# Attention scores from split q and k, in a kernel of attention and two dense layers

**Profile.** How to read it: one execution, slowest core, us unless ns; L and a number is a source line. 1 busy time by engine, 2 the same in 40 slices (tenths; PEclk the granted TensorE clock), 3 DMA queues, 4 the chain that set the end, 5 groups by cost and what they waited for, 6 DMA issues and landing times.

```text
span 1011.1 us, 21874 instructions
## 1 busy us (share of the span) xinstructions
PE 967.0 (96%) x8662; PEld 868.3 (86%) x8662; DVE 706.1 (70%) x1632; ACT 442.2 (44%) x1035; POOL 227.0 (22%) x349
## 2 busy tenths in 40 slices
PE   5689999999988999999999999999999999999998
PEld 2246877877878999999999999999999999788886
DVE  7698778776769996987946758787877778512110
ACT  6687788878775111111126642314232233423110
POOL 0023566556468212110010041121111110000000
PEclk9799999999999999999999999999999999999999
DMA  5776364445031022031243212322313117634320
GB/s 154 255 216 180 107 249 143 145 144 158 26 119 60 1 92 66 22 115 64 83 139 106 72 42 82 97 78 59 124 37 113 48 49 253 215 98 152 105 93 31
DMA packets 80756, 110.94 MB, mean 110 GB/s; under 512 B 7696, under 2 KB 49296, under 8 KB 80656
## 3 DMA queue, kind: packets, MB, share of 16 engines
q1 hardware_dynamic: 80656, 109.56, 33.9%
HBM read 67.97 MB, written 41.56 MB: 108 GB/s over the span
## 4 chain that ended last, share of the span: by engine, by line
PE 85%; DVE 9%; issue 2%; POOL 1%; ACT 1%; DMA 1%; SPq 0%; DVEq 0%; POOLq 0%; ACTq 0%
PE bank L1637 44%; PE bank L1673 14%; PE at_score L684 8%; PE bank L1656 8%; PE at_out L708 6%; DVE at_prob L517 4%; PE at_turn_lower L645 2%; PE at_score L261 1%; DVE pb_unit L212 1%; ACT bias_out L238 1%; PE at_score L677 1%; PE pb_acc L261 1%; DVE bias_out L218 1%; DVE t_lo L890 1%; DMA scratch_bias<-bias_out 1%
## 5 line engine op out<-in xcount | busy, mean ns | idle before, releaser
L1637 PE MATMUL bank<-t_hi,u_hi 128*128 128x288 f32 x1176 | 346.4, 295 | 4.2 <-DVE u_v L1310 3.1
L1637 PE MATMUL bank<-t_hi,u_lo 128*128 128x288 f32 x1176 | 346.9, 295 | 0.0
L1637 PE MATMUL bank<-t_lo,u_hi 128*128 128x288 f32 x1176 | 346.6, 295 | 0.0
L1637 PEld LDWEIGHTS bank<-t_hi,u_hi 128*128 128x128 f32 x1176 | 220.9, 188 | 5.7 <-DVE u_v L1310 3.8
L1637 PEld LDWEIGHTS bank<-t_lo,u_hi 128*128 128x128 f32 x1176 | 221.0, 188 | 0.0
L1637 PEld LDWEIGHTS bank<-t_hi,u_lo 128*128 128x128 f32 x1176 | 221.0, 188 | 0.0
L1493 ACT COPY u_p<-bank 128x288 f32<-128x288 f32 x84 | 33.1, 394 | 262.9 <-PE bank L1637 262.9
L517 DVE CUSTOM_DVE_ANT_0 at_prob<-at_score,ai_bias 128x576 f32<-128x576 f32 x128 | 91.7, 754 | 41.2 <-PE at_score L684 41.2
L487 POOL TENSOR_SCALAR at_prob<-at_prob,at_rinv 128x576 f32<-128x576 f32 x128 | 93.9, 746 | 92.5 <-DVE at_rinv L525 92.5
L572 ACT ACTIVATE at_prob<-at_prob,at_low 128x576 f32<-128x576 f32 x128 | 98.3, 772 | 0.0
L708 PE MATMUL at_out<-at_pt,ai_qkv 128*64 128x128 f32 (+1 forms) x1600 | 97.1, 267 | 1.0 <-issue 0.6
(11 more groups left out here) (107 smaller groups left out, 1687.9 us busy)
## 6 DMA issues: line engine op xcount, KB each, us to landing
scratch_g<-u_r SPq DMA_DIRECT2D x24, 576.0 KB, 2.9
g_raw<-scratch_g SPq DMA_DIRECT2D x8, 1536.0 KB, 6.8
scratch_bias<-bias_out SPq DMA_DIRECT2D x36, 295.5 KB, 3.3
ai_qkv<-in_qkv SPq DMA_DIRECT2D x16, 608.0 KB, 5.6
scratch_h<-u_r SPq DMA_DIRECT2D x12, 576.0 KB, 2.9
h_raw<-scratch_h SPq DMA_DIRECT2D x8, 864.0 KB, 4.8
ai_qkv<-in_qkv SPq DMA_DIRECT2D x16, 320.0 KB, 4.9
ai_bias<-scratch_bias SPq DMA_DIRECT2D x16, 288.0 KB, 2.9
```

What stands on the lines that cost most here:

```text
L1637: last = nc.tensor.matmul(to, w[:, weight, kt], t[c][:, act, kt], start=(kt == 0 and s == 0), stop=(kt == 1 and s == 2))
```

**Starting point.**

- time, median of 3 runs: 1013.72 us (1013.58 to 1018.66)
- the profiled execution: 1013.06 us, its span 1011.1 us
- mean granted clock of TensorE: 0.995 of full speed, 1.00 in every stretch of 25 us from 50 us on to 325 us
- busy over the span: TensorE 96%, VectorE 70%, ScalarE 44%, GpSimd 22%
- busy in the 25 us from 225 to 250 us: TensorE 24.25, VectorE 17.47, ScalarE 19.55, GpSimd 15.66 us
- score matmuls (L684): 544 records, first start 92.8 us, last start 294.6 us

**Computes.**

```python
def _attn_ref(q, k, v, w1, b1, w2):          # q, k, v: (4, 8, 576, 64) float32
    scores = np.matmul(q, k.transpose(0, 1, 3, 2)) / np.sqrt(64)
    ...
    h = np.maximum(x @ w1 + b1, 0.0)         # x: from log distances of positions
    scores = scores + (h @ w2).transpose(2, 0, 1)[None]
    scores = scores - np.max(scores, axis=-1, keepdims=True)
    attn = np.exp(scores)
    attn = attn / (np.sum(attn, axis=-1, keepdims=True) + 1e-09)
    return np.matmul(attn, v)

# its result, as x of 2304 tokens x 512, goes through two layers:
h = np.maximum(np.maximum(x @ w1, x @ w2), x @ w3)      # 512 -> 768
x = h @ w_out                                           # 768 -> 512
gate = 1.0 / (1.0 + np.exp(-(x @ w_gate)))              # 512 -> 1536
out = (gate * (x @ w_val)) @ w_out2                     # 1536 -> 512
```

**Change tried.** Each unit from 4 on gets a high part of its q and k, copied by ScalarE into a tensor of the one-pass type (two copies, in the steps eight and seven ahead of the unit's first), and a low part, the difference, made by GpSimd in the place of the q and k that were loaded (four pieces, in the steps seven to four ahead). Its scores are then high times high, high times low and low times high, accumulated in the same banks: twelve one-pass matmuls a step in place of four fp32 matmuls. Units 0 to 3 keep the fp32 matmuls. B is 4.

```diff
+        self.hi = [place(f"ai_hi{i}", [P, self.QK], carried.QK_HI + self.QK * i, F32R) for i in range(2)]
+        self.lo = [place(f"ai_lo{i}", [P, self.QK], carried.QKV[i], F32R) for i in range(self.LOADS)]
+        self.qk_hi, self.qk_lo = sem("qk_hi"), sem("qk_lo")
...
+    first_of = {u: min(s for s in range(NS) if order[s][0] == u) for u in range(UNITS)}
+    PIECES = ((0, S // 2), (S // 2, S), (S, S + (given.QK - S) // 2), (S + (given.QK - S) // 2, given.QK))
...
     # gpsimd, step s, behind norm(s + 1) and add_eps(s + 2)
+            for u in range(B, UNITS):
+                piece = s - first_of[u] + 7
+                if 0 <= piece < 4:
+                    own = slice(*PIECES[piece])
+                    pool.wait_ge(given.qk_hi, 2 * (u - B) + piece // 2 + 1)
+                    nc.gpsimd.tensor_tensor(given.lo[u % given.LOADS][:, own], given.qkv[u % given.LOADS][:, own],
+                                            given.hi[u % 2][:, own].bitcast(F32), ALU.subtract).then_inc(given.qk_lo, 1)
...
     # scalar, step s, behind take_lower(s)
+            for u in range(B, UNITS):
+                if s - first_of[u] in (-8, -7):
+                    own = slice(0, S) if s - first_of[u] == -8 else slice(S, given.QK)
+                    act.wait_ge(loaded[u % given.LOADS], 16 * (u // given.LOADS + 1))
+                    if u >= B + 2:
+                        act.wait_ge(scored, 2 * of_unit(u - 2, True))
+                    nc.scalar.copy(given.hi[u % 2][:, own], given.qkv[u % given.LOADS][:, own]).then_inc(given.qk_hi, 1)
...
     # tensor, scores(s)
+                if u >= B:
+                    if i == 0:
+                        pe.wait_ge(given.qk_lo, 4 * (u - B) + 4)
+                    hi, lo = given.hi[u % 2], given.lo[e]
+                    at = S + FULL * P if i == 0 else S + P * (i - 1)
+                    for half in range(2):
+                        for n, (qx, kx) in enumerate(((hi, hi), (hi, lo), (lo, hi))):
+                            for a in range(2):
+                                last = nc.tensor.matmul(halves[a][:, half], qx[rows[a], at:at + P],
+                                                        kx[rows[a], HALF * half:HALF * half + HALF], start=(n == 0), stop=(n == 2))
+                                if half and n == 2:
+                                    last.then_inc(scored, 1)
+                    return
```

More of the change, by code:

```diff
@@ L783 @@
     XO = 24448
+    QK_HI = 44560
     IDENT = 26752
```

**Forecast.** TensorE was taken to set the 2.98 us attention step, with a VectorE loop nearly as long. 18 us saved, less 7 us at unit starts and 3 us in units summing weights, left 8 us: 1006 us, within 996 to 1015.

**Effect.** Change in run time: +1.9%.

The changed kernel took 1033.39 us (median of 6 runs, 1031.9 to 1034.25), against 1013.65 us for the kernel before (6 runs): a ratio of 1.019, with a 95% interval of 1.0166 to 1.0215. It is 19.7 us slower, and outside the predicted range. The profiled execution took 1033.63 us, its span 1031.8 us.

A forecast was written before the change was run, and what follows sets the result against it.

The forecast's parts named there:

- The wait at unit starts: TensorE, first scores of each unit from 4 on: waits for GpSimd's last piece, 0.6 us mean, 12 times, 7 us given back.
- 3 us more for the units with other sums on GpSimd: Attention units that also sum weights on GpSimd: the gain is mostly lost there, another 3 us.
- The duration of a piece: One subtraction on GpSimd: 0.88 us for 288 columns and 0.97 us for 320, from 779 ns for a 128x256 one.
- the light case: Unit starts: 0.6 us taken as the mean wait, since VectorE's early work had delayed the normalization in the step shown.
- the one such delay in its own rows: In the profiled step before a unit start, VectorE's early work had delayed the normalization, which ended at 205.95 us.
- ScalarE can absorb the copies: Two copies a unit added on ScalarE, which was busy 19.6 of 25 us and can absorb them; no cost counted.
- The gain: Score matmuls from unit 4 on: 0.76 us in place of 1.07 us, 0.3 us saved in 60 steps, 18 us.
- the way to a slower time that the prediction named: One-pass products of the row halves do not overlap: 1.51 us, 0.44 us more a step, about 1040 us; slower's chance 0.16.
- the loop over VectorE: Second loop of an attention step, nearly as long as TensorE's 2.98 us: the score buffer is refilled only after VectorE reads it.

**Why the prediction was wrong.**

The forecast was 1006 us, faster by about 8 us; the kernel took 1033.4 us, slower by 19.7 us. The main cause is the place of the low parts: the subtractions on GpSimd come so late that TensorE waits for the last of them at the start of every unit, 19.4 us in twelve waits, and it works at its lower clock behind four of these. With the subtractions left out the kernel took 1013.75 us, 19.6 us less; with all of them done, but one step earlier and with unit 5 in fp32, it took 1005.91 us against 1023.40 us. The second cause is a load: with unit 5 alone left in fp32 the kernel took 1023.40 us, 10.0 us less. Without both causes it took 1003.29 us, 9.0 us below the kernel before.

- **The wait at unit starts was foreseen, and its size was wrong.** The step named GpSimd's order (normalization, epsilon, last piece) and took 0.6 us lost at each of twelve starts, 7 us in all, and 3 us more for the units with other sums on GpSimd. The waits were 1.6 us in the mean. About 0.43 us of eleven of them is there without the subtractions too (it was 0.48 us before the change), so against the kernel without subtractions the steps into unit starts lost 14.9 us, 1.2 us each. The duration of a piece was about right (0.87 us for 0.97). What failed was taking the light case for the mean: at four starts the wait was 1.07 to 1.09 us, which is 0.64 us more than without subtractions, but at seven it was 1.52 to 3.35 us, each time with an instruction for the dense layers on GpSimd or VectorE that delayed the last normalization and so the piece behind it. At one of them a 1.43 us instruction for the layers stood on GpSimd right before the last normalization, and TensorE waited 3.35 us. The forecast took the one such delay in its own rows for an exception and gave 3 us for sums on GpSimd; seven of twelve starts were delayed.
- **The clock was not in the sum.** The forecast priced a wait by its own length. Behind four of the twelve waits the granted clock fell to 0.50 (1.2 GHz), and the steps that followed took 3.9 to 5.0 us instead of 2.8; against the kernel without subtractions that is 5.9 us. The Trainium skill, "TensorE: Matmul & The Clock Gate", section "What's actually happening", says that the array runs at half its clock after idling and at the full clock after sustained work; the traces agree, with 0.50 from 190 to 195 us behind a stretch in which TensorE was busy 1.66 of 5 us, and 1.00 in both stretches when the subtractions were left out. Not every wait did it: behind one of 2.42 us the clock stayed at 1.00.
- **"ScalarE can absorb the copies" failed at one copy, a term that the forecast put at nothing.** It looked at busy time, 19.6 of 25 us, and not at when the copied data arrives. Units 0 to 3 are interleaved, so the buffer of unit 5 comes free only at 119.54 us, in the turn in which the copy is due, and its load was issued at 122.71 us behind eight weight loads. ScalarE works in order here and stood 8.79 us; TensorE waited for an instruction behind the copy whose input had long been ready. How much an earlier place of that load among the weight loads would give was not tried.
- **The gain was half of what was forecast.** The step said 0.3 us a step from six pairs at a steady 126 ns. The two row halves do overlap, so the way to a slower time that the prediction named (twelve products one after the other, 1040 us) did not happen, and that the time came near it is chance. But from the first score matmul to the first transpose it was 0.91 us, where the fp32 scores took 1.07 us: the first pair took 0.24 us and the others 0.13 us each. And the loop over VectorE, which the prediction had named, gained no more than that: from the first score matmul to VectorE's start it went from 1.42 to 1.24 us. With both causes gone, 55 steps gained 9.0 us, 0.16 us each.

In the forecast's own terms: 18 us gained were 9.0; the 10 us given back at unit starts were 20.1, clock included; and the copies, put at nothing, cost 10.0 us. That is 21 us slower than the 1012.26 us of the kernel before beside those runs, and 19.7 us slower than the 1013.65 us beside the change. That the kernel with earlier subtractions came out at 1005.91 us, the forecast time, does not bear the forecast out, since none of its terms had these sizes.

**What to carry to other kernels.**

Work that prepares an operand ahead is judged by when its last piece ends against when it is first read, and by when its own input lands, not by whether its engine has idle time: here one step more of lead, with one buffer more, turned 1023.4 us into 1005.9 us with the same work. An engine that works in order passes a wait on to everything behind it, so a copy that may meet a late load should not stand ahead of work that another engine needs. And a wait of TensorE of some microseconds can cost more than its length, since the steps behind it can run at the lower clock: 3.9 to 5.0 us instead of 2.8 here, at four of twelve waits.

**What the runs showed of the hardware.**

At full clock the first pair of one-pass score matmuls behind a wait took 0.21 to 0.24 us from its start to the next pair's, the ones after it 0.13 us (starts at 204.00, 204.24, 204.37 us and so on in the changed kernel; 208.17, 208.38, 208.51 us behind the wait of 1.81 us). So a burst of six pairs is dearer than six times the steady pace.

A subtraction on VectorE was slowed by one on GpSimd. The kernel without subtractions and with unit 5 in fp32, timeline:

```profile
200.29 0.75 DVE L920 TENSOR_TENSOR t_lo<-x_raw,t_hi 128x576 fp32r<-128x576 f32 x1
```

The kernel with the subtractions one step earlier:

```profile
200.58 0.88 POOL L515 TENSOR_TENSOR ai_lo<-ai_qkv,ai_hi 128x320 fp32r<-128x320 f32 x1
...
200.77 1.30 DVE L928 TENSOR_TENSOR t_lo<-x_raw,t_hi 128x576 fp32r<-128x576 f32 x1
```

The same instruction took 1.30 us beside a subtraction of GpSimd and 0.75 us without one; in the changed kernel it took 0.98 us beside one at 221.09 us. The Trainium skill, "GPSIMD Engine Reference", section "Specifications", says that GpSimd shares its SBUF interfaces with VectorE and contends with VectorE instructions that have two SBUF inputs; these two rows agree. Its part in the loss was small: the 0.98 us stood ahead of a unit start, 0.23 us more than alone, while VectorE's reading of the scores took 753 ns in the changed kernel and 754 ns before.
